# Attention with the keys and values of a head pair laid out as block diagonals, with two sets of buffers

## The edit

The keys of the two heads of a pair lie in one tile as a block diagonal: the first head's keys in the upper 64 partitions and the left 64 columns, the second head's in the lower partitions and the right columns, with zeros elsewhere. A score matmul then contracts over 128 partitions and gives both heads' scores in 128 columns, and the values are laid out in the same way, so a tile has 16 score and 16 value matmuls. Keys and values take twice the room, so there are two sets of buffers instead of three; queries, keys and values have tiles of their own, and keys and values are loaded in halves. DVE and GpSimd write the zeros at the start, and GpSimd writes those of the second set again before the second batch, since `uT` lies over it. The order at the start changes too: the matmuls on zeros are float32 and are also put between the first steps, the scores of a tile go before the values of the tile ahead of it, and the first `v_product` comes two steps later, with its weights split in two halves. Scores and values use other PSUM banks. The largest pieces of the diff:

```diff
-        ATTW = QW + 2 * KW
-        NATT = 3
-        att = [at("att0", 128, [P, ATTW]), at("att1", 138, [P, ATTW]), at("att2", 148, [P, ATTW])]
+        NATT = 2
+        q_sb = [at(f"q{n}", 128 + 18 * n, [P, QW]) for n in range(NATT)]
+        k_sb = [at(f"k{n}", 130 + 18 * n, [P, 2, KW]) for n in range(NATT)]
+        v_sb = [at(f"v{n}", 138 + 18 * n, [P, 2, KW]) for n in range(NATT)]
...
         def score_bank(j):
-            return V_OUT if j < 2 else SCORE
+            return (V_OUT if j < 2 else SCORE) + j % 2
+
+        def zero_half(eng, wide, e):
+
+            return eng.memset(wide[DH * e:DH * e + DH, 1 - e, :], 0.0)
...
-        attention_chunks = [range(K)] + [range(0)] * (J - 2) + [range(K, NWIN)]
+        attention_chunks = [range(0), range(K // 2), range(K // 2, K)] + [range(0)] * (J - 4) + [range(K, NWIN)]
...
-            def load_att(g):
+            def load_qk(g):
+                if g >= NATT:
+                    sp.wait_ge(s_scores, g - NATT + 1)
+                n, tile = g % NATT, att_in[g // J, g % J]
+                sp.dma_start(q_sb[n][:, :], tile[:, 0:QW]).then_inc(s_qk[n], 16)
+                for e in range(2):
+                    rows = slice(DH * e, DH * e + DH)
+                    sp.dma_start(k_sb[n][rows, e, :], tile[rows, QW:QW + KW]).then_inc(s_qk[n], 16)
+
+            def load_v(g):
                 if g >= NATT:
                     sp.wait_ge(s_av, g - NATT + 1)
-                n, qk = g % NATT, QW + KW
-                sp.dma_start(att[n][:, 0:qk], att_in[g // J, g % J, :, 0:qk]).then_inc(s_qk[n], 16)
-                sp.dma_start(att[n][:, qk:ATTW], att_in[g // J, g % J, :, qk:ATTW]).then_inc(s_att[n], 16)
+                n, tile = g % NATT, att_in[g // J, g % J]
+                for e in range(2):
+                    rows = slice(KEYS * e, KEYS * e + KEYS)
+                    sp.dma_start(v_sb[n][rows, e, :], tile[rows, QW + KW:QW + 2 * KW]).then_inc(s_att[n], 16)
 
...
+            for g in range(NATT):
+                load_qk(g)
+                load_v(g)
+            load_qk(NATT)
+            load_win(slice(FU, 2 * FU), s_winv)
             for b in range(B):
-                for g in range(NATT if b else 0, J + (NATT - 1 if b + 1 < B else 0)):
-                    load_att(b * J + g)
-                    if b == 0 and g == 1:
-                        load_win(slice(FU, 2 * FU), s_winv)
-                    if b == 0 and g == J - 1:
-                        load_weights()
-                if b == 0:
+                for g in range(b * J + NATT, (b + 1) * J):
+                    if g + 1 < (b + 1) * J + (b + 1 < B):
+                        load_qk(g + 1)
+                    load_v(g)
+                if b + 1 < B:
+                    load_weights()
+                    load_v((b + 1) * J)
                     sp.wait_ge(s_x, J)
                     sp.dma_start(woutT[:, :, :], w_out_t.rearrange("(k p) n -> p k n", p=P)).then_inc(s_woutT, 16)
-                if b + 1 < B:
-                    sp.wait_ge(s_gated, (b + 1) * NX)
-                    load_att((b + 1) * J + NATT - 1)
+                    sp.wait_ge(s_zero_k[1], 4)
+                    sp.wait_ge(s_zero_v[1], 4)
+                    load_qk((b + 1) * J + 1)
+                    load_v((b + 1) * J + 1)
                 else:
                     load_raw(0, range(NRAW))
                     load_raw(1, range(NRAW // 2))
                 for j in range(J):
                     sp.wait_ge(s_x1, b * J + j + 1)
                     sp.dma_start(x1_dram[b * S + j * P:b * S + (j + 1) * P, :], x_sb[:, j, :]).then_inc(s_x1_out[j], 16)
+                if b + 1 < B:
+                    load_qk((b + 1) * J + NATT)
...
+            pool.wait_ge(s_const, NCONST)
+            zero_half(nc.gpsimd, v_sb[1], 0).then_inc(s_zero_v[1], 1)
+            pool.wait_ge(s_zero_v[1], 1)
+            zero_half(nc.gpsimd, v_sb[1], 1).then_inc(s_zero_v[1], 1)
             pool.wait_ge(s_scores, 2)
...
+                    pool.wait_ge(s_gated, (b + 1) * NX)
+                    zero_half(nc.gpsimd, k_sb[1], 0).then_inc(s_zero_k[1], 1)
+                    pool.wait_ge(s_zero_k[1], 3)
...
+            for n in range(NATT):
+                for e in range(2):
+                    zero_half(nc.vector, k_sb[n], e).then_inc(s_zero_k[n], 1)
+            for e in range(2):
+                zero_half(nc.vector, v_sb[0], e).then_inc(s_zero_v[0], 1)
...
+            def zeros(blocks):
+                mm(ps[:, X_T, 0:blocks * P], warm[:, :], warm[:, :].unsqueeze(1).to_broadcast([P, blocks, P]),
+                   start=True, stop=True)
...
                 def scores(b, j):
 
                     g = b * J + j
-                    a = att[g % NATT]
-                    pe.wait_ge(s_qk[g % NATT], 16 * (g // NATT + 1))
+                    n = g % NATT
+                    pe.wait_ge(s_qk[n], 48 * (g // NATT + 1))
+                    if j < NATT:
+                        pe.wait_ge(s_zero_k[n], 2 + 2 * (b and n))
                     if j:
                         pe.wait_ge(s_sub, g)
                     if b and j == 2:
                         pe.wait_ge(s_x1, b * J)
                     for h in range(HP):
                         for c in range(NCH):
-                            for e in range(2):
-                                pr = slice(DH * e, DH * e + DH)
-                                k0 = QW + (h * NCH + c) * KEYS
-                                col = ((j % 2) * HP + h) * KEYS
-                                last = mm(ps[c * CHUNK:(c + 1) * CHUNK, score_bank(j) + e, col:col + KEYS],
-                                          a[pr, h * P + c * CHUNK:h * P + (c + 1) * CHUNK], a[pr, k0:k0 + KEYS],
-                                          start=True, stop=True)
+                            k0 = (h * NCH + c) * KEYS
+                            last = mm(ps[c * CHUNK:(c + 1) * CHUNK, score_bank(j), h * 2 * KEYS:(h + 1) * 2 * KEYS],
+                                      q_sb[n][:, h * P + c * CHUNK:h * P + (c + 1) * CHUNK], k_sb[n][:, :, k0:k0 + KEYS],
+                                      start=True, stop=True)
                     last.then_inc(s_scores, 1)
...
                 def values(j):
                     g = b * J + j
-                    a = att[g % NATT]
+                    n = g % NATT
                     pe.wait_ge(s_probT, g + 1)
-                    pe.wait_ge(s_att[g % NATT], 16 * (g // NATT + 1))
-                    if j:
-                        pe.wait_ge(s_x, g)
+                    pe.wait_ge(s_att[n], 32 * (g // NATT + 1))
+                    if j < NATT:
+                        pe.wait_ge(s_zero_v[n], 2 + 2 * (b and n))
+                    if j >= 2:
+                        pe.wait_ge(s_x, g - 1)
                     elif b:
                         pe.wait_ge(s_x1, b * J)
                     for h in range(HP):
                         for c in range(NCH):
-                            for e in range(2):
-                                pr = slice(KEYS * e, KEYS * e + KEYS)
-                                v0 = QW + KW + (h * NCH + c) * DH
-                                last = mm(ps[c * CHUNK:(c + 1) * CHUNK, VALUE + e, h * DH:(h + 1) * DH],
-                                          probT[pr, j % 2, h, c * CHUNK:(c + 1) * CHUNK],
-                                          a[pr, v0:v0 + DH], start=True, stop=True)
+                            v0 = (h * NCH + c) * DH
+                            last = mm(ps[c * CHUNK:(c + 1) * CHUNK, VALUE + j % 2, h * 2 * DH:(h + 1) * 2 * DH],
+                                      probT[:, j % 2, h, c * CHUNK:(c + 1) * CHUNK], v_sb[n][:, :, v0:v0 + DH],
+                                      start=True, stop=True)
                     last.then_inc(s_av, 1)
...
-                        if b == 0 and i == 0:
-                            pe.wait_ge(s_wlo, K)
+                    if b == 0 and i == 0:
+                        pe.wait_ge(s_wlo, ks[-1] + 1)
...
-                    for _ in range(NWARM):
-                        mm(ps[:, 7, 0:P], warm[:, :], warm[:, :], start=True, stop=True)
+                    zeros(4)
+                    zeros(4)
+                    zeros(2)
                     scores(b, 0)
+                    zeros(4)
+                    zeros(4)
                     transpose_prob(b, 0)
-                for j in range(J):
+                    scores(b, 1)
+                    values(0)
+                    zeros(2)
+                    transpose_x(0)
+                    transpose_prob(b, 1)
+                    scores(b, 2)
+                    values(1)
+                    transpose_x(1)
+                    transpose_prob(b, 2)
+                    v_product(0, first)
+                for j in range(0 if b else 2, J):
```

More of the change, by code:

```diff
@@ L70, in build_program @@
         mhalf = sb("mhalf", [P, 1])
-        warm = sb("warm", [P, P], BF16)
-        ARENA = 192
+        warm = sb("warm", [P, P])
+        ARENA = 196
```

(75 more changed lines are left out.)

## What the kernel has to compute

```python
def _attn_ref(q, k, v, mem_k, mem_v):            # q, k, v: (2, 8, 768, 64); mem: (2, 8, 8, 64)
    chunk, left_ctx, right_ctx = 32, 16, 8
    scale = 1.0 / np.sqrt(D)
    for c in range(S // chunk):
        c_start, c_end = c * chunk, c * chunk + chunk
        l_start, r_end = max(0, c_start - left_ctx), min(S, c_end + right_ctx)
        k_full = np.concatenate([mem_k, k[:, :, l_start:r_end]], axis=2)
        v_full = np.concatenate([mem_v, v[:, :, l_start:r_end]], axis=2)
        scores = scale * np.matmul(q[:, :, c_start:c_end], k_full.transpose(0, 1, 3, 2))
        scores = scores - np.max(scores, axis=-1, keepdims=True)
        a = np.exp(scores)
        a = a / (np.sum(a, axis=-1, keepdims=True) + 1e-09)
        out[:, :, c_start:c_end] = np.matmul(a, v_full)

def _moe_ref(x, w_in, g_ln, w_sg, b_sg, w_out):  # x: the attention's output, (2, 768, 512)
    u, v = gelu_tanh(x @ w_in) split in halves
    v_n = (v - mean(v)) / sqrt(var(v) + 1e-6) * g_ln
    v_s = einsum('ts,bsd->btd', w_sg, v_n) + b_sg
    return x + (u * v_s) @ w_out
# then: one expert per token, out = p * (relu(x @ w1[e]) @ w2[e])
```

## The kernel as it stood

| what | value |
|---|---|
| time, median of 3 runs | 433.34 us (432.0 to 435.73) |
| the profiled execution: time, span of the core | 435.51 us, 433.8 us |
| PE busy (share of the span), instructions | 408.3 us (94%), 3582 |
| PEld busy, instructions | 341.0 us (79%), 3583 |
| DVE / ACT / POOL busy | 236.4 / 191.3 / 52.5 us |
| chain that ended last: PE, issue, DVE, DMA | 90%, 3%, 3%, 1% |

### Profiler output for the unedited kernel

One profiled execution on the slowest core, in us unless ns is written; L12 is line 12 of the kernel. 1 busy time (PEld: TensorE's weight loads), 2 busy tenths in 40 slices (PEclk: granted clock), 3 DMA queues, 4 the chain that ended last, 5 costly groups with the idle time before them and its releaser, 6 DMA issues.

```text
span 433.8 us, 9630 instructions
## 1 busy us (share of the span) xinstructions
PE 408.3 (94%) x3582; PEld 341.0 (79%) x3583; DVE 236.4 (55%) x412; ACT 191.3 (44%) x292; POOL 52.5 (12%) x71
## 2 busy tenths in 40 slices
PE   6479999999989999999998799999999999999992
PEld 5367889998778788999774688888888888888881
DVE  2646569275347625566588927951128283687110
ACT  2323667212214345343424528843258283785330
POOL 2100022000000002100002011210111312212110
PEclk9989999899999999999999999999999999999998
DMA  8739940000437250000764965991117648292110
GB/s 311 274 124 340 401 173 0 2 0 8 164 105 271 93 195 0 2 0 0 264 239 134 354 225 175 328 354 65 48 48 246 222 164 303 78 317 82 48 38 22
DMA packets 23677, 67.42 MB, mean 155 GB/s; under 512 B 1934, under 2 KB 1950, under 8 KB 23648
## 3 DMA queue, kind: packets, MB, share of 16 engines
q1 hardware_dynamic: 21024, 59.38, 38.4%
q0 software_dynamic: 2624, 7.63, 5.0%
HBM read 60.71 MB, written 7.08 MB: 156 GB/s over the span
## 4 chain that ended last, share of the span: by engine, by line
PE 90%; issue 3%; DVE 3%; DMA 1%; ACT 0%; DVEq 0%; POOL 0%; ACTq 0%; POOLq 0%
PE ps L971 25%; PE ps L974 24%; PE ps L975 24%; PE ps L1219 3%; PE ps L993 2%; PE ps L1024 2%; PE ps L1212 2%; PE ps L1006 2%; PE ps L1037 2%; PE ps L1090 1%; PE ps L1089 1%; DMA att<-att_in 1%; DVE experts L622 1%; PE ps L1116 1%; PE ps L1156 1%
## 5 line engine op out<-in xcount | busy, mean ns | idle before, releaser
L622 DVE TENSOR_TENSOR experts<-raw,experts 128x1024 f32 (+1 forms) x64 | 75.0, 1219 | 4.9 <-ACT experts L431 4.9
L431 ACT CAST experts<-raw 128x1024 f32 (+1 forms) x64 | 64.9, 1050 | 9.2 <-DMA raw<-w 6.5
L919 DVE TENSOR_TENSOR hT_lo<-ps,hT_hi 128x512 fp32r<-128x512 f32 x30 | 20.7, 691 | 80.7 <-ACT hT_hi L556 80.7
L971 PE MATMUL ps<-experts,hT_hi 128*128 x120 | 49.2, 410 | 1.2 <-DVE hT_lo L919 1.2
L974 PE MATMUL ps<-experts,xsT_hi 128*128 x120 | 48.1, 401 | 0.0
L971 PE MATMUL ps<-experts,xsT_hi 128*128 x120 | 46.9, 391 | 0.7 <-DVE xsT_lo L787 0.7
L975 PE MATMUL ps<-experts,hT_lo 128*128 x120 | 46.9, 391 | 0.0
L974 PE MATMUL ps<-experts,hT_hi 128*128 x120 | 46.9, 390 | 0.0
L975 PE MATMUL ps<-experts,xsT_lo 128*128 x120 | 46.7, 389 | 0.0
L397 POOL DMA_INDIRECT xs<-x,gidx x17 | 19.7, 1157 | 113.4 <-DMA x<-x_sb 54.6
L974 PE MATMUL ps<-wsg_lo,vn_hi 128*128 128x384 f32 x96 | 32.9, 342 | 0.0
(11 more groups left out here) (197 smaller groups left out, 807.6 us busy)
## 6 DMA issues: line engine op xcount, KB each, us to landing
raw<-w SPq DMA_DIRECT2D x32, 1024.0 KB, 5.9
att<-att_in SPq DMA_DIRECT2D x12, 768.0 KB, 5.0
att<-att_in SPq DMA_DIRECT2D x12, 512.0 KB, 6.7
x<-x_sb SPq DMA_DIRECT2D x12, 256.0 KB, 2.4
wsg_f<-w_sg SPq DMA_DIRECT2D x1, 2304.0 KB, 13.1
win_f<-w_in SPq DMA_DIRECT2D x2, 1024.0 KB, 8.5
wout_f<-w_out SPq DMA_DIRECT2D x1, 1024.0 KB, 15.2
woutT<-w_out_t SPq DMA_DIRECT2D x1, 1024.0 KB, 11.2
```

The costliest lines, as they stand in the source:

```text
L431: nc.scalar.copy(experts[:, ds(slot + place(c), CH)], raw[:, c * CH:(c + 1) * CH]).then_inc(s_hi, 1)
L622: nc.vector.tensor_tensor(experts[:, ds(slot + (place(c) + MAT // 2), CH)], raw[:, c * CH:(c + 1) * CH], experts[:, ds(slot + place(c), CH ...
L919: v.tensor_tensor(hT_lo[:, ks, :], ps[:, 3 + n, :].rearrange("p (k t) -> p k t", k=KF // 2), hT_hi[:, ks, :], ALU.subtract).then_inc(s_hT, 1)
L971: mm(bank, a_hi, b_hi, start=first, stop=False)
```

## Forecast, written ahead of the run

The prediction took TensorE to bound both attention stages. From 433.3 us it took off 6 for stops and 2 for the opening, and added 1 for late keys and zeros: 426.3 us, 8 times in 10 between 419 and 433.

## Measured

The edit cost 4.1% of the run time.

The kernel became slower: 452.22 us median of 4 runs (447.72 to 453.37) against 433.18 us (432.0 to 435.73); the ratio is 1.0412 with a 95% interval of 1.0327 to 1.0497. The profiled execution took 452.6 us, its span is 450.9 us. Every ratio here counts only executions within 1.5% of the fastest one of the same kernel, as slower ones can be in a slow state of the chip.

A forecast was written before the change was run, and what follows sets the result against it.

The forecast's parts named there:

- The second batch loads its third tile's keys only after all stores of x1: Start of the second batch: this load order, with the second buffer's wait for zeros, was to lose about 1 us.
- The new opening keeps TensorE at work: First softmax: a busy TensorE may run the first tiles at the faster clock, about 2 us back.
- The matmuls themselves give little.: Score and value steps, 24 in all: -9 us if only instructions counted, +2 us if columns do; taken as 0.
- The estimate by columns: Wide score or value step: 32 instructions of 128 columns on four column bands, 0.88 us; +2 us over 24 steps.
- 7.95 us of stops in the first batch: Stops inside value or score matmul runs, read as waits for instruction blocks; fewer matmuls were to return about 6 us.
- The way to a slower end: Opening starved with two buffers: late weights and key waits 5 us, wide matmuls 2 us, stops remain; about 440 us, chance 0.09.

## Looking back

### Why the prediction was wrong

The prediction was 426.3 us, between 419 and 433, and faster; the kernel took 452.2 us, 4.1% more than before. The main cause is the order of two small pieces of work: TensorE waited for them, and its clock was at the lower level behind each wait. With only the keys of the second batch's third tile loaded ahead of the stores of x1, and the first weights split in one go, the changed kernel took 1.0041 (1.0001 to 1.0081) times the time of before instead of 1.0412 (1.0327 to 1.0497), with the block diagonals kept. What is left is the price of the new layout: with the narrow matmuls (64 rows each) and loads over all partitions as well, the median fell from 438.06 to 435.55 us (ten executions each, a difference near the noise). The two causes overlap, since slow loads make the waits longer: undoing the layout alone, with the order as changed, took the ratio to 1.0177 (1.0113 to 1.024).

- **"The second batch loads its third tile's keys only after all stores of x1 ...: about 1 us lost."** The place was right and the size was not. The keys came 7.6 us after TensorE's last product of the first batch; it had other work for part of that and waited 3.4 us for them. Moving the load ahead of the stores gave back about 7.7 us (ratio 1.0412 to 1.0234). Two things were left out: the load took 5.50 us at the lower rate of loads into half of the partitions, and behind the wait the next steps ran at half speed (scores 1.93 us instead of 1.01), with a granted clock of 0.66 from 140 to 150 us.
- **"The new opening keeps TensorE at work ...: about 2 us back."** This failed with its sign. The first product with the weights moved behind two tiles, and its weights were split into their high and low parts in two portions, with a softmax between them in ACT and DVE. TensorE waited 3.6 us for the first portion, stood 4.0 us for the second and was slow until 39.8 us, with products of 0.43 instead of 0.23 us. With the key load already moved, splitting in one go took the ratio from 1.0234 to 1.0041, and the scores of the first batch's fifth tile from 41.1 to 34.2 us. The wait for the first portion stays (3.3 us): the weights are issued behind the third tile's keys, at 8.68 us instead of 2.88, and then take 13.9 us to land instead of 9.5. I had looked at what TensorE does in the opening and not at the order in which ACT and DVE prepare for it.
- **The rate of the loads** was no term of the sum at all. Keys and values are now loaded into 64 neighbouring partitions at a time, and with the DMA engines fully busy a queue with such loads in it moved 223 to 278 GB/s, where whole rows moved 402 before. The kernel before with nothing changed but loads by halves (five loads for a tile instead of two) took 1.0117 (1.0041 to 1.0193) times as long, and with narrow matmuls on the new buffers the ratio fell from 1.0316 to 1.0177 when each load took every second partition of all 128 instead. The Trainium skill, page "SBUF — State Buffer", section "Door 1: The DMA port swizzle", says that partitions 0 to 63 reach only 8 of 16 ports, and so does the other half; the rates above agree with that, with full rows and half rows mixed in one queue, though no run here shows the ports. The Trainium skill's page "DMA: Bandwidth & Descriptors", section "Rules for kernel authors", advises one transfer of 128 partitions in place of two to the halves; the two halves of this block diagonal go to different columns and are loaded apart, and no run tried wide matmuls with loads over all partitions.
- **"The matmuls themselves give little. ... I take 0."** A wide step (the 16 score or value matmuls of a tile, of 128 rows) takes 1.01 us and a narrow one (32 of 64 rows) 0.79, so 24 steps cost 24 x 0.22 = 5.3 us more. With the narrow matmuls back alone the kernel took 450.74 us, about 4.2 us less by the ratios, within the noise of both. The estimate by columns (0.88 us) was on the right side, and then set to 0. Half of what the wide matmuls multiply are zeros.
- **Of 7.95 us of stops in the first batch, read as waits for instructions, about 6 us were to come back.** The stops went as forecast: in the first batch no such stop is left after the change, the instruction queue brings 3 packets instead of 6 there, and with narrow matmuls on the new buffers stops of 2.35 and 3.40 us return. But little of it was a net gain, since TensorE waited for weights and keys at the same place instead. The stops that came back with the narrow matmuls, 5.75 us, made the fifth tile's scores 2.0 us later. And with both orders set right those scores began at 34.16 us against 34.35 before, although 7.09 us of stops ahead of them were gone: TensorE waited 3.3 us for weights and 2.7 us for keys. That these stops are waits for instructions is read from their return with the number of instructions; no run measured a fetch by itself.
- **The way to a slower end** that the prediction named, a starved opening and a wait for keys, was the one that came, with about 440 us for it instead of 452 and a chance of 0.09.

With narrow matmuls, loads over all partitions and both order edits the median was 0.998 times that of before: the new opening and the two buffers, taken together, are no loss that ten executions show, and no gain either. The single steps (7.7, 4.2 and 6.1 us, and the split) don't add up exactly, as a wait in one place hides part of another; with intervals near 0.8% each, how the price divides between wide matmuls and half loads stays open.

### What to carry to other kernels

When a change moves a load or a preparation behind something else in an in-order queue, ask what the consumer does meanwhile: here a wait of TensorE of 3.4 to 4.0 us was followed by some 6 us at half its clock, and so was paid twice. Count a load by the partitions that it reaches, not only by its bytes: a block diagonal halves the number of matmuls, but fills half of them with zeros and, laid out as here, loads half of the partitions at a time. Waits that a change takes away are worth nothing as long as another wait ends at the same place.

### What the runs showed of the hardware

A queue in which loads into 64 neighbouring partitions are mixed with loads of whole rows moved 223 to 282 GB/s with all DMA engines busy; with the same rows taken by every second partition it moved 356 to 380 in the window from 10 to 20 us (282 there by halves). Float32 matmuls of 64 rows by 32 columns, eight tiles side by side with 64 columns streamed, take 0.79 us for 64 instructions; those of 128 rows by 32 columns with 128 columns streamed take 1.01 us for 32. After a stand of 4.0 us the same 512-column product took 0.43 us instead of 0.23: the granted clock was 0.52 from 33.5 to 39.8 us, the lower of TensorE's two levels (1.2 and 2.4 GHz) for nearly all of it, and 1.00 from 39.8 to 42.0.
